# Transposing the softmax probabilities with VectorE and DMAs instead of TensorE, with the softmax two blocks ahead

**Profile.** The page is one execution under the profiler, slowest core; times in us unless marked ns, Lnnn a source line. Parts: engine busy times, 40 slices in busy tenths (PEclk is TensorE's granted clock), DMA queues, the critical chain, the costliest instruction groups (busy, mean ns, idle before and its releaser), DMA issues.

```text
span 1394.2 us, 21088 instructions
## 1 busy us (share of the span) xinstructions
PE 1368.8 (98%) x6320; PEld 1115.3 (80%) x6320; DVE 1035.5 (74%) x1660; ACT 950.9 (68%) x1695; POOL 563.7 (40%) x424
## 2 busy tenths in 40 slices
PE   5999999999999999999999999999999999999997
PEld 4788888888888888888888888888888888888884
DVE  6577777777777777777787777777877777777777
ACT  3676776766767667677676676776766767667665
POOL 2534344334334344343434434344334334344346
PEclk9999999999999999999999999999999999999999
DMA  8000000000000000000000000000000000000000
GB/s 348 16 0 8 9 15 8 8 15 8 8 8 8 15 8 8 15 2 13 8 8 15 8 8 8 8 15 8 8 15 8 8 8 8 15 0 9 8 1 16
DMA packets 9525, 24.44 MB, mean 18 GB/s; under 512 B 1057, under 2 KB 1185, under 8 KB 8865
## 3 DMA queue, kind: packets, MB, share of 16 engines
q1 hardware_dynamic: 9504, 24.19, 4.9%
HBM read 17.89 MB, written 6.29 MB: 17 GB/s over the span
## 4 chain that ended last, share of the span: by engine, by line
PE 95%; DVE 3%; DMA 1%; ACT 0%; issue 0%; SPq 0%; POOL 0%; POOLq 0%
PE sums L487 13%; PE sums L488 13%; PE sums L486 13%; PE hidden L486 13%; PE hidden L488 13%; PE hidden L487 13%; PE attn L488 5%; PE attn L486 5%; PE attn L487 5%; PE attn L507 4%; DVE stage L445 1%; DVE stage L451 1%; DVE probs L411 1%; DMA stage<-kvT 1%; DVE neg_max L377 0%; PE hidden L507 0%
## 5 line engine op out<-in xcount | busy, mean ns | idle before, releaser
L267 POOL TENSOR_TENSOR g_lo<-stage,g_hi 128x512 fp32r<-128x512 f32 x384 | 508.6, 1324 | 790.4 <-ACT g_hi L329 790.3
L458 DVE SCALAR_TENSOR_TENSOR g_lo<-hidden,g_hi 128x512 fp32r<-128x512 f32 x384 | 265.4, 691 | 265.8 <-ACT g_hi L342 264.3
L342 ACT ACTIVATE g_hi<-hidden 128x512 fp32r<-128x512 f32 x384 | 230.0, 599 | 281.1 <-PE hidden L488 271.8
L445 DVE SCALAR_TENSOR_TENSOR stage<-stage 128x512 f32<-128x512 f32 x384 | 270.9, 705 | 23.1 <-ACT stage L351 21.4
L351 ACT ACTIVATE stage<-hidden 128x512 f32<-128x512 f32 x384 | 230.1, 599 | 74.1 <-PE hidden L488 42.6
L451 DVE TENSOR_TENSOR stage<-hidden,stage 128x512 f32<-128x512 f32 x384 | 265.5, 691 | 13.1
L329 ACT ACTIVATE g_hi<-stage 128x512 fp32r<-128x512 f32 x384 | 242.1, 630 | 31.7 <-DVE stage L451 31.6
L486 PE MATMUL sums<-g_hi,w2o_lo 128*128 128x512 f32 x384 | 152.8, 398 | 4.4 <-POOL g_lo L267 2.8
L486 PE MATMUL hidden<-x_hi,w1i_lo 128*128 128x512 f32 x384 | 152.0, 396 | 1.5 <-DVE x_lo L395 1.5
L486 PE MATMUL sums<-g_hi,w1o_lo 128*128 128x512 f32 x384 | 153.3, 399 | 0.0
L488 PE MATMUL sums<-g_lo,w2o_hi 128*128 128x512 f32 x384 | 151.7, 395 | 0.0
(11 more groups left out here) (107 smaller groups left out, 2090.2 us busy)
## 6 DMA issues: line engine op xcount, KB each, us to landing
q_raw<-qT SPq DMA_DIRECT2D x24, 256.0 KB, 2.7
stage<-kvT SPq DMA_DIRECT2D x12, 512.0 KB, 8.8
outT<-stage SPq DMA_DIRECT2D x24, 256.0 KB, 2.0
stage<-w_out SPq DMA_DIRECT2D x2, 1024.0 KB, 14.1
stage<-w_in SPq DMA_DIRECT2D x2, 1024.0 KB, 14.1
stage<-w_inT SPq DMA_DIRECT2D x1, 1024.0 KB, 13.9
probs<-w_sr SPq DMA_DIRECT2D x1, 64.0 KB, 1.9
```

Source lines behind the costliest of these rows:

```text
L267: nc.gpsimd.tensor_tensor(g2_lo[s % RING][:], g2[s % RING], g2_hi[s % RING][:].bitcast(F32), ALU.subtract).then_inc(g2_split, 1)
L342: nc.scalar.activation(g1_hi[s % RING][:], h1[s % HBANKS], ACT.Relu).then_inc(g1_hi_done, 1)
L445: nc.vector.scalar_tensor_tensor(g2[s % RING], g2[s % RING], 1.0, g2[s % RING], ALU.min, ALU.mult).then_inc(bent_done, 1)
L458: nc.vector.scalar_tensor_tensor(g1_lo[s % RING][:], h1[s % HBANKS], 0.0, g1_hi[s % RING][:].bitcast(F32), ALU.max, ALU.subtract).then_inc ...
```

**Starting point.**

| | before |
|---|---|
| median of 3 runs | 1396.41 us (1396.28 to 1396.53) |
| span of the profiled execution | 1394.2 us; no total of its own is listed, the runs are 2.2 us longer than its span |
| TensorE busy, matmuls | 1368.8 us, 98%, 6320 |
| TensorE granted clock | 1.000 |
| VectorE, ScalarE, GpSimd busy | 74%, 68%, 40% |
| bytes moved by DMA | 24.44 MB, 9525 packets |

**Computes.**

```python
kv_pool = kv.reshape(B, H//4, 4, W//4, 4, C).mean(axis=(2, 4))   # 768 keys
k = v = kv_pool.reshape(B, -1, C) @ w_sr
s = scale * (q @ k.T); s = s - s.max(-1); a = exp(s) / (sum + 1e-9)
x = a @ v                                    # 12288 x 128
h = x @ w_in;   x = max(0.01*h, h) @ w_out           # d_ff 2048
h = x @ w2_in;  g = h if h>=1, 0 if h<=-1, else (h+1)**2/4
return g @ w2_out
```

**Change tried.** The first two blocks (BY_PE = 2) are transposed as before. For the other 22, `transpose_squares` lets VectorE transpose every 32x32 square of a tile of 128x768 into `squares`, four instructions a block, in slots 3, 5, 7 and 9; `move_squares` then has SyncE issue 16 DMAs that carry each quarter of the partitions to its place in `moved`, 32 partitions x 6 x 128 elements each (98,304 bytes, in runs of 512). Both buffers lie in staging space of the weights. The queries are permuted on the host so that the quarters fit. ScalarE makes the high halves from `moved` in slots 7 to 12 and GpSimd the low halves, which VectorE made before; `values` runs in slots 9 to 14. The softmax of a block is done in the iteration before: iteration j attends to block j+2 and multiplies the values of block j+1. Iteration 0 does the scores of blocks 1 and 2, and the transposes of block 1, on tables of its own (`FIRST_...`, `NEXT_...`). SyncE's order in an iteration is: queries of block j+3, output of block j-2, moves of block j+2.

```diff
-TRANSPOSE_SLOT = {9 + k: k for k in range(KC)}
-VALUE_SLOT = {10 + k: k for k in range(KC)}
+SPLIT_SLOT = {7 + k: k for k in range(KC)}
+VALUE_SLOT = {9 + k: k for k in range(KC)}
+BLOCK_SLOT = {2 * t + 3: t for t in range(SUB)}
+FIRST_SCORE = {0: 0, 1: 1, 3: 2, 4: 3}
+FIRST_EXP = {1: 0, 2: 1, 4: 2, 5: 3}
+FIRST_NORMALISE = {2: 0, 3: 1, 5: 2, 6: 3}
+FIRST_TRANSPOSE = {7 + i: (2 * i, 2 * i + 1) for i in range(KC // 2)}
+FIRST_VALUE = {8 + i: (2 * i, 2 * i + 1) for i in range(KC // 2)}
+NEXT_SCORE = {9 + 2 * t: t for t in range(SUB)}
+NEXT_EXP = {10: 0, 12: 1, 14: 2, 15: 3}
+NEXT_NORMALISE = {11: 0, 13: 1, 15: 2}
+NEXT_BLOCK = {12: 0, 14: 1}
+NEXT_Q_SLOT = 6
...
+            def move_squares(a):
+
+                sp.wait_ge(squares_ready, SUB * (a - BY_PE + 1))
+                sp.wait_ge(pT_split, KC * a)
...
+                for i in range(QUADS):
+                    for j in range(QUADS):
+                        sp.dma_start(moved_by_quad[j * SQ:(j + 1) * SQ, :, i, :],
+                                     squares_by_quad[i * SQ:(i + 1) * SQ, :, j, :]).then_inc(pT_moved, 16)
...
+                    if do.values and not do.first and s in SPLIT_SLOT:
+                        k = SPLIT_SLOT[s]
+                        pool.wait_ge(pT_hi_done, KC * (j + 1) + k + 1)
+                        nc.gpsimd.tensor_tensor(pT_lo[k][:], pT_raw[k], pT_hi[k][:].bitcast(F32),
+                                                ALU.subtract).then_inc(pT_split, 1)
...
+                if not (isinstance(a, int) and a <= BY_PE):
+                    act.wait_ge(squares_ready, SUB * (a - BY_PE - 1) + t + 1)
...
+                if by_pe(a):
+                    act.wait_ge(probsT_ready, KC * a + k + 1)
+                else:
+                    act.wait_ge(pT_moved, 16 * MOVES * (a - BY_PE + 1))
...
+            def transpose_squares(a, t):
+                dve.wait_ge(probs_ready, SUB * a + t + 1)
...
+                elif t == 0:
+                    dve.wait_ge(pT_moved, 16 * MOVES * (a - BY_PE))
+                nc.vector.transpose(squares_by_tile[:, :, t, :],
+                                    probs[t][:].rearrange("p (b r) -> p b r", r=SQ)).then_inc(squares_ready, 1)
...
-            def values(a, k):
+            def values(a, k, attended):
+                if k == 0 and attended is not None:
+                    pe.wait_ge(exp_done, SUB * attended)
                 pe.wait_ge(pT_split, KC * a + k + 1)
...
-                    if do.attend and s > 0 and s in SCORE_SLOT:
-                        score(j + 1, SCORE_SLOT[s])
-                    if do.attend and s in TRANSPOSE_SLOT:
-                        transpose(j + 1, TRANSPOSE_SLOT[s])
-                    if do.attend and s < FC - 1 and s in VALUE_SLOT:
-                        values(j + 1, VALUE_SLOT[s])
+                    if do.attend and not do.first and s > 0 and s in SCORE_SLOT:
+                        score(j + 2, SCORE_SLOT[s])
+                    if do.values and not do.first and s in VALUE_SLOT:
+                        values(j + 1, VALUE_SLOT[s], j + 3 if do.attend else NB)
```

More of the change, by code:

```diff
@@ L91, in build @@
         ident = sb("ident", P)
-        stage = [sb(f"stage{k}", FF) for k in range(KC)]
+        stages = sb("stages", KC * FF)
+        stage = [stages[:, k * FF:(k + 1) * FF] for k in range(KC)]
+        squares = stages[:, FF:FF + SUB * KEYS]
+        moved = stages[:, FF + SUB * KEYS:FF + 2 * SUB * KEYS]
+        assert FF + 2 * SUB * KEYS <= (KC - 2) * FF
         W1O_RAW, W1IT_RAW, W1I_RAW, W2I_RAW, W2O_RAW = stage[:5]
@@ L141, in build, with score_buffers, by_pe @@
         lin_sum = attn[:, TB:TB + P]
-        second_scores, second_probsT = hidden[:, HBANKS * TB:HBANKS * TB + KEYS], h2[0]
+        second_scores = hidden[:, HBANKS * TB:HBANKS * TB + KEYS]
         def scores_of(a, t):
-            if not isinstance(a, int) or a > 1:
+            if not isinstance(a, int) or a > 2:
                 return scores
-            return first_scores[t] if a == 0 else (scores, second_scores)[t % 2]
+            return {0: first_scores[t], 1: (scores, second_scores)[t % 2], 2: second_scores}[a]
         def probsT_of(a, k):
[L153 to L159, removed]
+            return first_probsT[k] if a == 0 else (probsT, sum2)[k % 2]
+        def score_buffers(a):
+            return {0: SUB, 1: 2}.get(a, 1) if isinstance(a, int) else 1
+        def by_pe(a):
+            return isinstance(a, int) and a < BY_PE
         w_sr_loaded = sem("w_sr_loaded")
@@ L269, in iteration @@
                                                 ALU.subtract).then_inc(g2_split, 1)
-                    if do.split_q and s == SPLIT_Q_SLOT:
-                        split_queries(j + 2)
+                    if do.split_q and s == (FC - 1 if do.first else SPLIT_Q_SLOT):
+                        split_queries(j + 3)
             every_iteration(pool, iteration)
@@ L342, in iteration @@
                         nc.scalar.activation(g1_hi[s % RING][:], h1[s % HBANKS], ACT.Relu).then_inc(g1_hi_done, 1)
-                    if do.attend and s == FC - 1:
+                    if do.values and s == FC - 1:
                         attended_hi(j + 1)
@@ L503, in transpose @@
                     pe.wait_ge(probs_ready, SUB * (a + 1))
-                elif k >= buffers(a):
-                    pe.wait_ge(pT_split, KC * a + k - buffers(a) + 1)
+                elif a == 1 and k >= 2:
+                    pe.wait_ge(pT_split, KC * a + k - 1)
                 for t in range(SUB):
@@ L558, in _ @@
             for k in range(KC):
-                values(0, k)
+                values(0, k, None)
             pe.wait_ge(lin_split, 1)
@@ L591, in mlp2_in @@
                         pe.wait_ge(x2_split, j)
+                    if isinstance(j, int) and n == 0:
+                        pe.wait_ge(exp_done, SUB * (BY_PE + 1))
                     banks = h2_banks(do)
@@ L613, in iteration @@
                         mlp1_in(s)
-                    if do.attend and s == FC - 1:
-                        values(j + 1, VALUE_SLOT[s])
-                    if do.attend and s == 0:
-                        score(j + 1, 0)
+                    if do.first:
+                        if s in FIRST_SCORE:
+                            score(1, FIRST_SCORE[s])
+                        if s in NEXT_SCORE:
+                            score(2, NEXT_SCORE[s])
+                        for k in FIRST_TRANSPOSE.get(s, ()):
+                            transpose(1, k)
+                        for k in FIRST_VALUE.get(s, ()):
+                            values(1, k, None)
+                    elif do.attend and s == 0:
+                        score(j + 2, 0)
                     if do.mlp2 and do.mlp2_end and s == 0:
```

125 lines of the change are left out of this document (95 added, 30 removed).

**Outcome.** Run time went down by 2.6%.

The changed kernel takes 1359.88 us (median of 4 runs, 1358.8 to 1361.16), the kernel before 1396.47 in the runs beside it: a ratio of 0.9739, 95% interval 0.9727 to 0.9751. It is 36.6 us faster, inside the range and 12.6 us above the forecast. It lies outside the forecast's own case (1339 to 1355 us, chance 0.70) and in that of the small stalls (1355 to 1372, chance 0.20). The profiled execution has a span of 1357.0 us, 37.2 less than before.

A forecast was written before the change was run, and what follows sets the result against it. The prediction took TensorE to bound the kernel: 1396.4 - 58.1 (transposes removed) + 3.3 (GpSimd's late half) + 5.7 (start-up) = 1347.3 us, with a range of 1339 to 1372 us.

The forecast's parts named there:

- small stalls: Slots 7 to 12: GpSimd and VectorE hold each other up, 11 to 26 us instead of 3.3; chance 0.20.
- The bound: Steady iteration: TensorE is busy all 56.32 us, so a step removed is gained unless another engine becomes late.
- The rival in which the freed steps return as waits at the block's end: Block's end (x2 and next x_lo): freed steps come back as waits, time 1396 us; chance 0.01.
- The price of a group: TensorE: four transposes cost 0.35 + 0.09 = 0.44 us; 22 blocks x 6 groups save 58.1 us.
- Scores, VectorE, ScalarE: Steady iteration: moved scores cost zero, VectorE has 41.9 us in 53.7, ScalarE up to 1 us late but recovers.
- GpSimd, +0.15 us a block: Group 0's low half on GpSimd: 0.2 us of slack before TensorE wants it, costing 3.3 us in all.
- The moves, D = 12 us: A block's 16 DMAs on the queue: 12 us from first issue to last landing, fitting a steady iteration.
- the serial rival: A block's 16 DMAs run one behind the other at 1.9 us each, 30.4 us, time 1499; chance 0.05.
- the estimate near 1620: The moves: a fixed 2.0 us per DMA beside its bytes, taken serially, about 36 us a block.
- W = 24 us: Steady iteration: time the moves may take, from slot 14 until TensorE would run dry at slot 6.
- The start-up, +5.7 us: Iterations 0 and 1: lost waits for halves, queries and moves total 5.7 us, from 3 to 16.
- rival of late moves: Moves outlast the window, TensorE stops at slot 6: 134 us plus 18 at the start, time 1499; chance 0.05.

The follow-up runs named there:

- experiment 1: Changed kernel with the halves of the moved probabilities made one slot earlier (slots 6 to 11): 1350.59 us, ratio 0.9676 to the kernel before.
- experiment 5: Changed kernel with halves one slot earlier, block 3's queries split early and block 3's transposes four slots later in iteration 1: 1343.67 us, ratio 0.9620.
- experiment 6: Changed kernel with six groups of four TensorE transposes put back in iterations 1 to 21, results unread: 1409.59 us, ratio 1.0097 to the kernel before.
- experiment 2: Changed kernel with the low halves of the moved probabilities made by VectorE instead of GpSimd: 1370.36 us, ratio 0.9810 to the kernel before.
- experiment 7: Changed kernel with 16 more DMAs of the same form ahead of the real ones, into buffers nobody reads: 1368.61 us, one execution.
- experiment 8: Changed kernel with 16 extra unread DMAs ahead of the real ones and SyncE also waiting for the block's second split of x: 1559.44 us, one execution.
- experiment 3: Changed kernel with block 3's queries split in slot 11 of iteration 0, into idle buffers, instead of slot 15: 1357.40 us, ratio 0.9718.
- experiment 4: Changed kernel with VectorE's transposes of block 3 four slots later, in iteration 1 only: 1354.84 us, ratio 0.9702 to the kernel before.

**Why the prediction was right, and where it missed.**

**The bound.** Right. TensorE set the time before and does now, and a step taken from it came back whole in the middle: 53.70 us an iteration as soon as the half is early (experiments 1 and 5). The rival in which the freed steps return as waits at the block's end is seen only in the last iterations, 0.9 us in all.

**The price of a group.** Right: 0.44 predicted, 0.44 in five of the six groups of experiment 6 and 0.465 as their mean, read from the start-to-start distance and not from the 0.60 us that the row shows as duration.

**Scores, VectorE, ScalarE.** Right. The transpose took 0.966 us, 0.95 was taken; an iteration has 42.6 us of VectorE (41.9 predicted) and 32.2 of GpSimd (30.2 predicted, the difference is the stretch of some of its 23 operations).

**GpSimd, +0.15 us a block.** This step was mis-sized: it is 0.42 on average, 8.8 us instead of 3.3. The count up to the start of GpSimd's operation was exact to 0.04 us. What failed is the weighing. There were 0.2 us of slack, less the lead of the weight load, and a stretch of 0.35 us was known from the tail. The prediction named this wait as the sign that the slack is used up, but took it as a rival because "in the middle VectorE and GpSimd hardly meet now". But the new operation fills a place in which GpSimd was idle, and in a fixed rhythm what stands beside that place stands there in every block. The timeline of DVE of the kernel before shows it, in slot 8:

```profile
720.80 0.69 DVE L445 SCALAR_TENSOR_TENSOR stage<-stage 128x512 f32<-128x512 f32 x1
```

GpSimd's own operation ended at 719.47 + 1.29 = 720.76. A second one behind it had to start within this `bend`, which ends at 721.49, even with the 0.48 us that ScalarE's extra half pushes it back. The tail gave the right size (0.35 to 0.4; it became 0.44) and the wrong frequency: the waits view counts 19 such waits, and not one of the iterations 2 to 21 is shorter than 54.05 us. The rule of the Trainium skill (SBUF — State Buffer, Terms) that the prediction set aside holds; only its use there was too dear, since 1.2 us a block meant whole instructions waited out. By experiment 2 and the counts there, what is lost is the rest of one, less 0.13 us.

**The moves, D = 12 us.** Right. SyncE's timeline shows 16 of them in one block:

```profile
676.68 10.47 SPq L261 DMA_DIRECT2D stages<-stages  x16
```

The last of them is issued 0.65 us before the end of these 10.47 and lands 2.2 us after its issue: 12.0 in all. Each takes 2.2 us and they overlap, so the serial rival (30.4) and the estimate near 1620 from the Trainium skill's fixed cost (DMA: Bandwidth & Descriptors, Anatomy of one DMA) both fell: that cost does not add up in a row on this queue. The queue's share rose from 4.9% to 16.2%, and outside iteration 1 nothing waited for it. W = 24 us held: experiment 7 needs 10.4 + 10.4 - 0.65 of issue and 2.2 to landing, 22.4, and fits. In experiment 8 the last low half is done at 843.86 us, and VectorE's transpose starts at 875.32, 31.5 later. TensorE waits 6.7 of them, so W is 24.7. That the time of experiment 8 came out on its number is in part luck: 6.7 us of waiting and some 2 of half clock an iteration stand in place of 9 of waiting.

Two numbers of the rival of late moves don't add up. With D = 30.4 the start costs 20.1 us, 18 more than the 1.7, not 18 in place of them. And the 49.1 us of gain are used up at 21 x (D - 24) + (D - 12), which is D = 25.7 and not 26.6. Neither touches the forecast.

**The start-up, +5.7 us.** This is the other mis-sized term: 11.3. Iteration 0 lost 2.2 us where 1.9 were predicted, and the 0.4 ahead of it are not the change's. The rest is iteration 1. The query wait was 2.2 (1.4 predicted), the wait in slot 2 some 0.45 (0.7), the wait for the moves 2.6 at TensorE (1.7). The moves of that block took 13.3 us, from 91.05 to 104.39, and not 12. The two long waits were each followed by a stretch at half clock of 1.5 to 2 us, which the sum did not have at all. These make 2.2 + 0.45 + 2.6 + about 3.5 = 8.7, all that iteration 1 lost beside the late half. Why the query wait was 0.8 us longer than counted stays open. Removing the waits gave back 2.5 and 5.0 us (experiments 3 and 4). The slow stretches are read from the timeline and were not removed by themselves; in experiment 4 one was absent for no reason that the trace shows.

**The rival that came nearest** is "many small stalls" (1355 to 1370): by its number it is where the kernel landed, but less than half of the excess (5.5 of 11.9 us in the span) is that mechanism. That the time stayed inside the range is partly luck: the room that the range left for this rival was filled, for the larger part, by something else. There is one stall a block, not many, and experiment 1 takes it away by one digit. The rest is start-up and the 0.9 us at the end.

Open: why the query wait was longer than counted, which of the two waits ahead of the first group of experiment 6 holds it up, and why the clock fell after one wait and not after the same one elsewhere.

**What to carry to other kernels.**

When work moves from one engine to another, write down for each moved step when its operands are ready and which instructions of the neighbour that shares its memory stand there in the rhythm; a slack smaller than what may be left of one instruction of that neighbour is no slack, because in a fixed rhythm the meeting can come in every period, as it did here. Count only the neighbour's instructions that stretched here, those with two operands in SBUF. Starting such a step one slot ahead costs nothing where the buffers allow it, and was worth 9 of the 21 us here. Price a wait of TensorE as long as the 2.2 us seen here with the slow stretch that may follow it, and look at start-up iterations by themselves, since their buffers are filled in another order.

**What the runs showed of the hardware.**

- **Half clock after a wait, not always.** After the wait in slot 6 of iteration 1 matmuls 0.43 us apart followed in the change (2.6 us), in experiments 1 (2.5), 2 (2.7) and 3 (2.2), and in 7 and 8 (13.2, where the clock fell while the wait was still on). In experiment 6 the same wait of 2.7 us was followed by none, and its granted clock is 1.00 there. The wait of 2.15 us for the queries was followed by them in the change and in experiments 1 and 8, and by none in experiments 2, 4, 6 and 7, though 4 and 6 have the same code on TensorE up to there. No run shows what decides it. The timeline of PE of experiment 6:

```profile
106.53 0.50 PE L595 MATMUL hidden<-x_hi,w1i_lo 128*128 128x512 f32 x1 [2.71 <-DVE g_lo L549]
106.86 0.39 PE L596 MATMUL hidden<-x_hi,w1i_hi 128*128 128x512 f32 x1
107.09 0.40 PE L597 MATMUL hidden<-x_lo,w1i_hi 128*128 128x512 f32 x1
```

- **An engine's operation is stretched by what is left of its neighbour's, less 0.13 us**: by 0.45 us when 0.59 of a `bend` were left, by 1.10 when 1.23 of a GpSimd subtraction were left. This held for VectorE's steps with two operands in SBUF; its steps with one in PSUM, and its transposes, were not stretched.
- **A transpose of 128x768 on VectorE costs what a row maximum of that size costs**: 0.966 us against 0.947.
- **Small moves come nearly free.** Sixteen of 96 KB a block overlap behind an issue time of 0.65 us each and are done in 12.0 us. Twice as many left a steady iteration at 53.91 us (54.17 in the change), though VectorE then waited 1.9 us for them. In iteration 1, where less time is left, they cost 2.6 us, and doubled 13.2.
